# Weight splits and probability scaling in another order at the start of a fused attention and two-layer MLP kernel

### What is the reference?

```python
def _attn_ref(q, k, v):                      # (4, 8, 576, 64)
    ...
    q_d = q.reshape(B, H, Sd, factor, D).mean(axis=3)      # factor 4, same for k and v
    ...
    out_up = np.repeat(sm_attn(q_d, k_d, v_d), factor, axis=2)
    mask = np.abs(pos[:, None] - pos[None, :]) < factor
    scores = np.where(mask, scale * np.matmul(q, k.transpose(0, 1, 3, 2)), -1000000000.0)
    ...
    return (out_up + softmax(scores) @ v).astype(np.float32)

def _moe_ref(x, w_in, w_out, g_ln):          # x (2304, 512), w_in (512, 1024)
    h = x @ w_in
    solu = h * softmax(h)
    ln = (solu - mean(solu)) / np.sqrt(var(solu) + 1e-06) * g_ln
    return (ln @ w_out).astype(np.float32)

def _moe2_ref(x, w_in, w_out):               # w_in (512, 2048)
    h = x @ w_in
    return ((h * np.cos(h)) @ w_out).astype(np.float32)

out = _moe2_ref(_moe_ref(_attn_ref(q, k, v) as tokens x features, ...), ...)
```

### What does the change do?

It puts instructions in other places of the engines' lists, and it issues 4 instead of 2 matmuls in one of the two `keep_busy` calls of each pair at the start. The in-weight splits of the start go from 4, 2, 2, 0 per pair to 2, 2, 2, 2 on ScalarE and from 4, 1, 1, 2 to 0, 2, 2, 4 on VectorE. The in-weight loads go ahead of the loads of pairs 2 and 3. On GpSimd the scaling of the coarse probabilities of pair 1 goes behind the sums of pair 2, and that of pairs 2 and 3 stays behind the sums, ahead of the next pair's token split. In tiles 0 to 3 the squares, the out-weight copies and the normalising of tile t move on ScalarE to the end of tile t, ahead of the exponentials of the next pair; the out-weight splits move on VectorE from before `add_scales` to behind `times_hidden`. No operation is added except the `keep_busy` matmuls.

```diff
--- before.py
+++ after.py
@@ -348,14 +348,14 @@
             load_qk(1)
             load_vblk(0)
             load_v4(1)
+            load_in1(0)
+            load_vblk(1)
+            load_in1(1)
             load_qk(2)
-            load_in1(0)
-            load_in1(1)
-            load_vblk(1)
+            load_in1(2)
             load_v4(2)
-            load_in1(2)
+            load_in1(3)
             load_qk(3)
-            load_in1(3)
             load_vblk(2)
             load_v4(3)
             sp.dma_start(gs[:], g_ln).then_inc(g_loaded, DMA)
@@ -490,16 +490,14 @@
             sum_q(1)
             sum_k(1)
             sum_v(0)
-            group_probs(0)
             for i in range(FRONT):
-                if i == 0:
-                    group_probs(1)
+                group_probs(i)
+                if i:
+                    split_quarter(0, i - 1)
                 sum_q(i + 2)
                 sum_k(i + 2)
                 sum_v(i + 1)
-                if 0 < i < FRONT - 1:
-                    group_probs(i + 1)
-                split_quarter(0, i)
+            split_quarter(0, FRONT - 1)
 
             for t in range(TILES):
                 i = pair_of(t)
@@ -510,11 +508,12 @@
                         split_quarter(t + 1, c)
                 elif t + 1 < TILES:
                     split_x(t + 1)
-                if i is not None and i + 2 < PAIRS:
-                    sum_q(i + 2)
-                    sum_k(i + 2)
-                if i is not None and i + 1 < PAIRS:
-                    sum_v(i + 1)
+                if i is not None:
+                    if i + 2 < PAIRS:
+                        sum_q(i + 2)
+                        sum_k(i + 2)
+                    if i + 1 < PAIRS:
+                        sum_v(i + 1)
                 if t == FRONT - 1:
                     split_quarter(t + 1, KC - 1)
                 deviation(t)
@@ -662,27 +661,20 @@
                     local_exp(i + 1)
                     group_exp(i + 1)
                 split_quarter(0, i)
-                for c in ((0, 1, 2, 3), (4, 5), (6, 7), ())[i]:
-                    split_in1(c)
+                split_in1(2 * i)
+                split_in1(2 * i + 1)
 
             for t in range(TILES):
                 i = pair_of(t)
                 chunks = chunks_of(t)
-                if 0 < t <= FRONT:
-                    squares(t - 1)
                 if i is not None and i > FRONT:
                     group_exp(i)
                     local_exp(i)
-                if 0 < t <= FRONT:
-                    normalise(t - 1)
                 if t == FRONT - 1:
                     for c in range(KC - 1):
                         split_quarter(t + 1, c)
                 elif t + 1 < TILES:
                     split_x(t + 1)
-                if t < FRONT:
-                    split_out1(2 * t)
-                    split_out1(2 * t + 1)
                 if t:
                     split_ln(t - 1, 0)
                 if i is None:
@@ -707,8 +699,12 @@
                     hidden_exp(t)
                     if t:
                         split_ln(t - 1, 1)
+                    squares(t)
                     if t == FRONT - 1:
                         split_quarter(t + 1, KC - 1)
+                    split_out1(2 * t)
+                    split_out1(2 * t + 1)
+                    normalise(t)
                 for g, c in chunks[1:]:
                     copy_x2(g, c)
 
@@ -892,30 +888,28 @@
                 if i + 2 <= FRONT:
                     group_max(i + 2)
                     local_shift(i + 2)
-                for c in ((0, 1, 2, 3), (4,), (5,), (6, 7))[i]:
+                for c in ((), (0, 1), (2, 3), (4, 5, 6, 7))[i]:
                     split_in1(c)
 
             for t in range(TILES):
                 i = pair_of(t)
-                chunks = chunks_of(t)
-                if i is not None and i > FRONT:
-                    group_max(i)
-                    local_shift(i)
-                if 1 < t <= FRONT:
-                    split_ln(t - 2, 1)
                 if i is not None:
+                    if i > FRONT:
+                        group_max(i)
+                        local_shift(i)
                     probs(i)
                 hidden_max(t)
                 if t:
                     split_ln(t - 1, 0)
-                if not chunks:
+                if i is not None and not chunks_of(t):
+                    add_scales(i)
+                times_hidden(t)
+                if t:
+                    split_ln(t - 1, 1)
+                if t < 4:
                     split_out1(2 * t)
                     split_out1(2 * t + 1)
-                    add_scales(i)
-                times_hidden(t)
-                if t >= FRONT:
-                    split_ln(t - 1, 1)
-                if i is not None and chunks:
+                if i is not None and chunks_of(t):
                     add_scales(i)
 
             split_ln(TILES - 1, 0)
@@ -1124,7 +1118,7 @@
             for i in range(FRONT):
                 transpose_probs(i, 1)
                 transpose_probs(i, 3)
-                keep_busy(i, 2)
+                keep_busy(i, 4)
                 transpose_probs(i, 0)
                 transpose_probs(i, 2)
                 keep_busy(i + 1, 4)
```

### Where does the old version spend its time?

How to read it: one execution, slowest core, us unless ns; L and a number is a source line. 1 busy time by engine, 2 the same in 40 slices (tenths; PEclk the granted TensorE clock), 3 DMA queues, 4 the chain that set the end, 5 groups by cost and what they waited for, 6 DMA issues and landing times.

```text
span 725.3 us, 12913 instructions
## 1 busy us (share of the span) xinstructions
PE 710.7 (98%) x4937; PEld 629.7 (87%) x4937; DVE 393.4 (54%) x740; ACT 358.1 (49%) x747; POOL 167.3 (23%) x261
## 2 busy tenths in 40 slices
PE   7889999999999999999999999999999999999998
PEld 4567889889889898999989989989989989989986
DVE  5779974664562232329785464445444544554462
ACT  3567874655564544627654343434344343434343
POOL 6876764453521212100010010001000100100010
PEclk9899999999999999999999999999999999999999
DMA  8833322231106200300001000100010010001001
GB/s 295 305 111 113 104 73 72 90 124 46 53 2 253 96 0 1 117 1 0 1 1 45 1 0 1 45 0 1 1 44 0 1 43 0 0 0 43 0 0 43
DMA packets 10180, 38.63 MB, mean 53 GB/s; under 512 B 1296, under 2 KB 1296, under 8 KB 9488
## 3 DMA queue, kind: packets, MB, share of 16 engines
q1 hardware_dynamic: 10128, 37.92, 14.9%
HBM read 33.20 MB, written 4.72 MB: 52 GB/s over the span
## 4 chain that ended last, share of the span: by engine, by line
PE 94%; DVE 3%; issue 1%; POOL 1%; ACT 1%; POOLq 0%; ACTq 0%
PE ps L1179 28%; PE ps L1194 28%; PE ps L1075 14%; PE ps L1106 14%; PE ps L1090 2%; PE ps L990 2%; PE ps L1052 1%; PE ps L1038 1%; PE ps L1027 1%; PE ps L1002 1%; PE ps L983 1%; DVE xT L824 1%; PE ps L1012 1%; DVE w_split L834 1%; PE ps L1114 1%
## 5 line engine op out<-in xcount | busy, mean ns | idle before, releaser
L1179 PE MATMUL ps<-y_hi,wi 128*128 128x384 f32 x768 | 212.2, 337 | 0.0
L1179 PEld LDWEIGHTS ps<-y_hi,wi 128*128 128x128 f32 x768 | 140.4, 188 | 4.4 <-issue 0.3
L939 DVE TENSOR_SCALAR whole<-turn 128x384 f32<-128x384 f32 x96 | 45.9, 478 | 159.6 <-ACT turn L729 159.5
L1179 PE MATMUL ps<-y_lo,wi 128*128 128x384 f32 x384 | 128.9, 336 | 0.0
L729 ACT ACTIVATE turn<-ps,quarter 128x384 f32<-128x384 f32 x96 | 55.5, 579 | 144.7 <-PE ps L1179 144.7
L1194 PE MATMUL ps<-wo_hi,g_lo 128*128 128x512 f32 x288 | 113.9, 396 | 0.0
L1194 PE MATMUL ps<-wo_lo,g_hi 128*128 128x512 f32 x288 | 113.7, 395 | 0.0
L524 POOL TENSOR_TENSOR y_lo<-xT,y_hi 128x1536 fp32r<-128x1536 f32 x7 | 24.6, 3510 | 379.8 <-ACT y_hi L650 379.8
L1194 PE MATMUL ps<-wo_hi,g_hi 128*128 128x512 f32 x288 | 111.9, 389 | 0.0
L1106 PE MATMUL ps<-ln_hi,w_split 128*128 128x384 f32 x384 | 102.1, 339 | 0.0
L734 ACT ACTIVATE turn<-turn 128x384 f32<-128x384 f32 x96 | 50.5, 526 | 74.3 <-DVE turn L942 74.3
(11 more groups left out here) (100 smaller groups left out, 959.9 us busy)
## 6 DMA issues: line engine op xcount, KB each, us to landing
qk_in<-in_qk SPq DMA_DIRECT2D x16, 586.0 KB, 4.0
vblk<-in_v_blocks SPq DMA_DIRECT2D x16, 384.0 KB, 4.7
v<-in_v_rows SPq DMA_DIRECT2D x16, 288.0 KB
result<-o_sb SPq DMA_DIRECT2D x18, 256.0 KB, 2.1
raw_i<-in_w_in SPq DMA_DIRECT2D x1, 4096.0 KB, 13.3
raw<-in_w SPq DMA_DIRECT2D x4, 512.0 KB, 6.4
raw<-in_w SPq DMA_DIRECT2D x2, 1024.0 KB, 7.6
raw_o<-in_w_out SPq DMA_DIRECT2D x1, 2048.0 KB, 7.4
```

What stands on the lines that cost most here:

```text
L939: nc.vector.tensor_scalar(whole[s % 2][:], turn[s % 2][:], ROUND, -ROUND, ALU.add, ALU.add).then_inc(whole_ready, 1)
L1179: last = nc.tensor.matmul(hT_ps[s % 4], wi[:, j, w, part], x[y][:, c, :], start=(c == 0 and w == 0 and x is y_hi), stop=(c == KC - 1 and w ...
```

### How long did it take before?

| what | before |
|---|---|
| time, median of 3 runs | 726.34 us (724.18 to 727.04) |
| the profiled execution | 727.04 us, span 725.3 us, mean granted clock 0.993 |
| TensorE (PE) busy | 710.7 us, 98% of the span |
| VectorE (DVE), ScalarE (ACT), GpSimd (POOL) busy | 393.4, 358.1, 167.3 us |
| TensorE busy in 0 to 100 us, in steps of 10 us | 6.96, 8.36, 7.94, 9.37, 8.37, 8.85, 9.79, 9.78, 9.79, 10.00 us |
| waits of PE for the pair sums before `scores` (L983 for L828) in 0 to 80 us | 3.1 us in 2 waits (2.0 and 1.1) |
| start of tile 0's hidden product (L1075), of tile 1's, of tile 2's | 45.98, 57.67, 69.24 us |
| TensorE's granted clock, 30 to 34 us | 0.50 |

### What was predicted before the run?

TensorE, busy 98% of the span, was taken to bound the kernel. A start gain of -4.5 us and a tile cost of +4.2 us gave -0.3 us, so 726.0 us, range 722.8 to 729.0.

### Faster or slower?

The edit cost 0.97% of the run time.

The changed kernel takes 732.74 us (median of 4 runs, 731.81 to 733.48), the kernel before 725.73 us beside it. The ratio is 1.0097, with a 95% interval from 1.0073 to 1.0121: slower by 1.0%. The forecast was 726.0 us and no change; the time lies above its range.

What follows compares the result with a forecast made beforehand.

Steps and rivals of the forecast that it cites:

- the delay of 2.5 us: Tiles 1 to 4: out-weight copies (1.33 us) and normalising (1.24 us) ahead on ScalarE make the exponentials end about 2.5 us later.
- The gain at the start: Pairs 0 to 3 and the sum of pair 4: together about -4.5 us at the start of tile 1.
- the cost of the tiles: Tiles 1 to 4: late probabilities with about 1 us of slack, about 1 us new TensorE wait per tile, +4.2 us.
- The largest part of it, 3.1 us: Start: four instead of two idle matmuls should prevent the 0.50 clock; blocks of 6.8 us would take 3.7 us.
- The last 1.1 us of the 4.5: Before the sum of pair 4: two out-weight splits (2.79 us) leave, where TensorE waited 1.1 us.
- The 2 us wait for the pair sum: Start, pair 1: four VectorE splits (4.47 us) move behind the sum, so TensorE's wait of 2.03 us goes.
- The out-weight splits on VectorE: Tiles 1 to 4: the splits move ahead of the scores' maxima, but fit under the ScalarE delay.
- The strongest way to the other side: Idle matmuls don't hold the clock, start gains 1 us, tiles lose 4: 730 us; slower by over 0.5%, chance 0.15.

### Why was the prediction wrong?

**The main cause.** In tiles 1 to 4 the change makes ScalarE normalise the tile before ahead of the next pair's exponentials. ScalarE works through its list in order, and the normalising needs a scale that GpSimd computes from the squares. So the exponentials wait for a result that TensorE wants only later: in the kernel before, where it was made behind them, it was still ready 1.1 us before its use in tile 1. The pair's probabilities come late, and TensorE, which was 98% busy and sets the time, stands at their transposes. With this one move made in the kernel before, and nothing else, the kernel took 732.92 us against 724.28 us beside it, a ratio of 1.0116 (1.0085 to 1.0147); the whole change had 1.0097 (1.0073 to 1.0121). With everything of the change except the new tile orders of ScalarE and VectorE, that is with the new start alone, it took 724.07 us, as the kernel before beside it (ratio from 0.9986 to 1.0021). The Trainium skill's page "PSUM — Partial Sum Buffer", section "Engine vs sequencer instructions", states that the queues of ScalarE, VectorE and GpSimd are strictly first in, first out. These traces agree: in the kernel with this one move ScalarE stood idle for 1.39 us in front of the normalising of tile 1, up to 58.40 us, while the maxima that the coarse exponentials behind it need had been ready since 56.25 us.

**Direction of each part: half right.** The prediction expected a cost in tiles 1 to 4 from ScalarE's order, and that is where it came. It added up the lengths of the out-weight copies (1.33 us) and of the normalising (1.24 us); the wait for GpSimd's scale was not in the sum. That wait is the step it missed: with the copies, and VectorE's splits, back in their old places the kernel took 733.86 us, and ScalarE stood for 1.39 us where the copies had been. In tiles 1 to 3 the copies happen to fill that wait, so the delay of 2.5 us came near the measured 3.0 by luck; in tile 4, where 1.91 us of wait are left behind the copies, it did not. It expected a gain of equal size at the start, and that did not come.

**The gain at the start was put at 4.5 us; none was seen.** This term and the cost of the tiles, below, are the two that failed, each by over 4 us. The largest part of it, 3.1 us, came from a stretch of the profiled execution in which the granted clock was 0.50 and work took 6.8 instead of 3.7 us. The prediction took this as a part of the kernel, and expected two more idle matmuls per pair to prevent it. But the profiled execution of the kernel before had a mean granted clock of 0.993, and 17 launches of the same kernel beside the experiments had 0.995 to 1.000, with spans of 720.2 to 724.3 us instead of 725.3. The ten launches of the kernel with the new start alone had 0.995 to 1.000 too, so no effect of the added idle matmuls on the clock is seen in them. Profiled once more the kernel before began tile 0 at 43.72 instead of 45.98 us, with one half-clock stretch that cost some 1.7 us; without it that would be 42.0, an estimate. The five profiled executions with the new start began it at 42.06 to 43.27 us at full clock. The Trainium skill's page "TensorE: Matmul & The Clock Gate", section "What's actually happening", says that the window of the monitor behind this clock runs freely and isn't set back when a kernel starts, so that the point of the change at a kernel's start varies between runs. Falls in the middle of a kernel that differ from launch to launch are what was measured here; what places them no run here shows.

The last 1.1 us of the 4.5 were the wait before the sum of pair 4, in tile 0, behind two out-weight splits. This wait did go. Tile 0 lasted 11.7 us before, and 10.65 us in an execution whose order up to there is that of the changed kernel; in the profiled execution of the changed kernel itself it lasted 11.35, since TensorE waited 0.33 us for a low part of the tokens. At the start of tile 1 the gain is lost in the spread of the start, 53.7 us before (estimated as above) against 52.7 to 54.6.

**The 2 us wait for the pair sum did go, but was paid elsewhere.** Moving four VectorE splits away took the wait of 2.0 us away, as predicted. In the kernel with the new start alone waits for the coarse probabilities stand in its place: 0.89 us at pair 1, 0.67 at pair 2 and 0.81 at pair 3, where the kernel before had 0.67 us at pair 3 alone. The one at pair 1 comes from the new order: its scaling on GpSimd now stands behind the sums of pair 2, and these waited for a load that the in-weights had overtaken. The scaling of pair 2 stood behind sums before, too; that its lateness had been hidden under the wait of 2.0 us is likely, but no run shows it. The timeline of GpSimd in the changed kernel, with the first of these sums (L401) and the scaling of pair 1 (L439):

```profile
16.88 0.67 POOL L401 TENSOR_TENSOR pairs_q<-qk_in 128x288 f32<-128x288 f32 x1 [2.35 <-DMA qk_in<-in_qk]
...
21.79 0.91 POOL L439 TENSOR_TENSOR gpr<-gpr,soft 96x432 f32<-96x432 f32 x1
```

The prediction priced none of this; it had named only the splits and the idle matmuls as costs of the start.

**The cost of the tiles was put at 4.2 us; it is about twice that, 8.9 us.** Per tile the prediction took a delay of 2.5 us for the exponentials, 1 us of slack, and then only 1 us of wait. Its own numbers give 1.5. The trace shows more: the probabilities of tile 1 are ready 8.5 us after the tile's start instead of 5.5, so the delay is 3.0 us. TensorE waits 0.72 us for the coarse and 1.01 us for the fine ones, and tiles 1 to 3 last 1.8, 1.7 and 1.9 us longer than in the second profile of the kernel before. Tile 4 was taken to be like them. There the normalising waits 1.91 us for its scale, since GpSimd first waits for a quarter of tile 4's tokens, which ScalarE now copies only behind the squares; TensorE then waits 2.01 us. First GpSimd, then ScalarE in tile 4 of the changed kernel, which starts at 94.45:

```profile
96.00 0.46 POOL L451 TENSOR_TENSOR x_lo<-xT,x_hi 128x128 fp32r<-128x128 f32 x1 [1.94 <-ACT x_hi L594]
...
99.06 1.24 ACT L614 ACTIVATE u<-u,stats 128x1024 f32<-128x1024 f32 x1 [1.91 <-POOL stats L470]
```

With only the normalising moved in the kernel before, the quarter stayed ahead of the squares, and tile 4 was 1.7 us longer. In the changed kernel it is 3.5 us longer even with eight idle matmuls put into that pause, in a trace in which the granted clock stayed at 1.00. In tiles 1 to 3 it is the other way round: the normalising alone costs 2.1, 2.1 and 2.3 us, for there VectorE's out-weight splits still stand ahead of the pair sums and TensorE waits 0.5 us per tile for these, which it doesn't in the changed kernel. So the two totals are near each other, but not tile by tile. For the whole change the sum is 1.8 + 1.7 + 1.9 + 3.5 = 8.9 us, against 0.8 us gained up to the start of tile 1 in the profiles. In the profiled execution of the changed kernel a fall of the clock in tile 4 comes on top, which makes the spans differ by 10.4 us (733.3 and 722.9) where the medians differ by 7.0. A launch of the changed kernel at a mean granted clock of 1.000 still had a span of 730.0 us, against 720.2 to 721.9 us of five such launches of the kernel before.

**The out-weight splits on VectorE, called covered by the ScalarE delay:** this was right for the whole change, where they add next to nothing on top: with them and their copies back in their old places the kernel took 733.86 us. But they are no free move. With ScalarE's order put back and VectorE's kept, the kernel took 727.44 us, 3.4 us above the kernel before: 1.41 us of splits ahead of the maxima make ScalarE wait 0.60 and 0.19 us for them, and TensorE waits 0.97 us in tile 1 for a copy on ScalarE that comes 0.9 us later.

**The strongest way to the other side** was given as 730 us, by a start that gains 1 us. The direction was this one, and so was its reason, that the time at half clock would not come back. But it put the loss of the tiles at 4 us where it was 8.9, and it stood with a chance of 0.15 only; a gain read from a single execution carried the rest of the forecast.

### What carries over to other kernels?

On an engine that works in order, ask of each moved instruction what it waits for, not only how long it takes: 1.2 us of normalising with a wait of 1.4 us in front held up a chain with 1 us of slack, and the limiting engine lost 2.1 to 2.3 us in each of tiles 1 to 3 by this one move. Before a stretch at half clock is counted as a saving, compare the mean granted clock of the profiled execution with that of other launches; if they differ, that time is in the median in part at most. When a wait disappears, look in the new trace for the wait that took its place before the gain is booked.

### What did the runs show of the hardware that was not expected?

The granted clock falls in different places in different launches of the same program: the kernel before had stretches at 0.50 from 8.2 to 11.6 us and from 28.7 to 35.5 us in one execution, and only from 28.4 to 31.8 us in the next. Beside the experiments its two launches with a mean of 0.995 took 725.30 and 726.07 us, its three with 1.000 took 721.98 to 723.20 us; that is as much as many changes to a kernel bring. The falls near 28 us and the one in tile 4 of the changed kernel came with pauses of TensorE of 2.0 us, and stood between 0.3 us before and 0.9 us after their end. But with the out-weight work back in its old place the clock fell at 63.1 us too, behind pauses of no more than 0.56 and 0.74 us, and eight idle matmuls in the pause of tile 4 did not make the launches faster.
